# Last key tile's scores in two PSUM banks, batch 3 cut as 512 x3, 448 x3, 256, and four smaller moves at the start and the batch crossings

**Profile.** The page is one execution under the profiler, slowest core; times in us unless marked ns, Lnnn a source line. Parts: engine busy times, 40 slices in busy tenths (PEclk is TensorE's granted clock), DMA queues, the critical chain, the costliest instruction groups (busy, mean ns, idle before and its releaser), DMA issues.

```text
span 1618.9 us, 37704 instructions
## 1 busy us (share of the span) xinstructions
PE 1602.8 (99%) x15616; PEld 1539.3 (95%) x15616; DVE 1379.9 (85%) x1907; ACT 1169.9 (72%) x2014; POOL 36.3 (2%) x28
## 2 busy tenths in 40 slices
PE   9999999999999999999999999999999999999997
PEld 8999999999999999999999999999999899999996
DVE  7788888899988888889988888888998888888886
ACT  7777767677776767778776777767877666666775
POOL 5200000000000000000000000000000000000000
PEclk9999999999999999999999999999999999999999
DMA  4100000112000000012100000002110000000000
GB/s 152 44 19 13 30 18 30 52 45 65 15 30 18 30 13 19 30 52 64 48 30 13 18 30 13 30 18 69 54 43 32 13 21 26 9 32 14 16 19 29
DMA packets 29401, 53.16 MB, mean 33 GB/s; under 512 B 2736, under 2 KB 18736, under 8 KB 29232
## 3 DMA queue, kind: packets, MB, share of 16 engines
q1 hardware_dynamic: 29232, 50.76, 9.7%
HBM read 37.89 MB, written 12.85 MB: 31 GB/s over the span
## 4 chain that ended last, share of the span: by engine, by line
PE 94%; DVE 4%; ACT 1%; issue 0%; DMA 0%; SPq 0%; ACTq 0%
PE ps_av L407 49%; PE ps_h L429 16%; PE ps_y L453 15%; PE ps_s L369 13%; DVE attn_lo L719 1%; DVE attn L711 0%; ACT attn_hi L571 0%; DVE g_sb L758 0%; DVE g_sb L752 0%; PE ps_s L489 0%; DVE g_sb L744 0%; DVE x_sb L728 0%; DMA raw<-z_all 0%; DVE v_lo L796 0%; ACT attn L562 0%
## 5 line engine op out<-in xcount | busy, mean ns | idle before, releaser
L562 ACT ACTIVATE attn<-ps_s 128x448 f32<-128x448 f32 (+3 forms) x696 | 342.6, 543 | 424.2 <-PE ps_s L369 424.1
L407 PE MATMUL ps_av<-attn_hi,v_hi 64*128 64x448 f32 (+3 forms) x2744 | 546.4, 363 | 3.1 <-DVE x_sb L728 2.1
L711 DVE SCALAR_TENSOR_TENSOR attn<-ps_s,attn 128x448 f32<-128x448 f32 (+3 forms) x696 | 403.1, 619 | 162.3 <-ACT attn L562 159.5
L407 PE MATMUL ps_av<-attn_hi,v_lo 64*128 64x448 f32 (+3 forms) x2744 | 540.6, 360 | 0.1
L407 PE MATMUL ps_av<-attn_lo,v_hi 64*128 64x448 f32 (+3 forms) x2744 | 537.0, 360 | 0.0
L719 DVE TENSOR_TENSOR attn_lo<-attn,attn_hi 128x896 fp32r<-128x896 f32 (+4 forms) x364 | 386.4, 1062 | 57.2 <-ACT attn_hi L571 31.3
L407 PEld LDWEIGHTS ps_av<-attn_hi,v_hi 64*128 64x128 f32 x2744 | 388.1, 184 | 15.4 <-issue 5.0
L407 PEld LDWEIGHTS ps_av<-attn_hi,v_lo 64*128 64x128 f32 x2744 | 389.4, 184 | 10.4 <-POOL v_lo L868 1.1
L407 PEld LDWEIGHTS ps_av<-attn_lo,v_hi 64*128 64x128 f32 x2744 | 388.8, 184 | 9.6
L369 PE MATMUL ps_s<-z_mv,z_hi 64*128 64x448 f32 (+3 forms) x1388 | 343.2, 363 | 0.5 <-DVE attn L711 0.5
L571 ACT ACTIVATE attn_hi<-attn 128x896 fp32r<-128x896 f32 (+4 forms) x364 | 337.1, 926 | 0.0
(11 more groups left out here) (108 smaller groups left out, 1921.1 us busy)
## 6 DMA issues: line engine op xcount, KB each, us to landing
raw<-v_all SPq DMA_DIRECT2D x48, 256.0 KB, 2.8
u_sb<-u_win SPq DMA_DIRECT2D x21, 448.0 KB, 3.8
out<-y_sb SPq DMA_DIRECT2D x18, 448.0 KB, 3.1
z_raw<-z_win SPq DMA_DIRECT2D x21, 224.0 KB, 3.7
raw<-z_all SPq DMA_DIRECT2D x11, 256.0 KB, 3.4
u_sb<-u_win SPq DMA_DIRECT2D x5, 512.0 KB, 4.4
out<-y_sb SPq DMA_DIRECT2D x5, 512.0 KB, 2.7
raw<-w_all SPq DMA_DIRECT2D x8, 256.0 KB, 2.7
```

The costliest lines, as they stand in the source:

```text
L407: done = mm(ps_av[:, c, 0:WIDTHS[n]], v[rows, j * MODEL + c * P:j * MODEL + (c + 1) * P], a[rows, 2 * slot(n, p) + e, 0:WIDTHS[n]], start= ...
L562: act.activation(attn[:, slot(n, p), e, 0:WIDTHS[n]], scores_bank(n, p)[:, e, 0:WIDTHS[n]], ACT.Relu, scale=1.0 / SEQ / SEQ).then_inc(relu ...
L711: dve.scalar_tensor_tensor(a, scores_bank(n, p)[:, e, 0:WIDTHS[n]], 0.0, a, ALU.max, ALU.mult).then_inc(attn_ready, 1)
```

**Timings so far.**

| what | value |
|---|---|
| time, median of 3 runs | 1619.77 us (1619.52 to 1620.26) |
| the profiled execution | 1620.66 us |
| its span, first to last instruction | 1618.9 us |
| PE busy | 1602.8 us, 99% |
| DVE busy | 1379.9 us, 85% |
| ACT busy | 1169.9 us, 72% |
| POOL busy | 36.3 us, 2% |

**Reference program.**

```python
scores = (1.0 / S) * np.matmul(z, z.transpose(0, 2, 1))      # z: 4 x 3136 x 64
attn = np.maximum(scores, 0.0) ** 2
x = u * np.matmul(attn, v)                                   # u, v: 4 x 3136 x 256
h = np.maximum(x @ w_in, 0.0)                                # 256 -> 1024
conv_out = sum(conv_w[k] * hp[:, k:k + S, :] for k in range(3))   # hp: h with a row of zeros at each end
y = (h / (1.0 + np.exp(-conv_out))) @ w_out                  # 1024 -> 256
```

**Patch.**

1. The last tile's scores. `last_scores` writes hi x hi into bank 0 of `ps_s` on one half and the two mixed products into bank 1 on the other half; which half has two changes from block to block. ACT copies bank 1 (scale 1/SEQ), DVE adds bank 0 (`add_last`), and after `split_attn` of the pair before it squares the relu (`square_last`), one DVE instruction more per block. The scores of the next block's pair 0 wait for `last_added` instead of `attn_ready`.
2. Batch 3 is cut 512, 512, 512, 448, 448, 448, 256. `NARROW` is spread to step 17.
3. The first piece of z comes in one transfer, and `round_first` waits for all of it. Of the blanks, 7 stand ahead of the first scores and 3 after the third pair's.
4. `LATER_AT` puts v pieces 6 to 8 4, 1 and 2 steps later, pieces 9 to 12 of v and piece 3 of z 1 step later; `ACROSS` is one less.
5. The scores of block 1's pair 3 are issued in step 12 of block 0 instead of step 0 of block 1, into `ps_y`.
6. In block 27 ACT does the relu of `h` after `feed` instead of ahead of the scores.

```diff
-EVEN, TAPER = (448,) * 7, (512,) * 5 + (320, 256)
+EVEN, TAPER = (448,) * 7, (512,) * 3 + (448,) * 3 + (256,)
...
-            ("z", 2): 9, ("v", 6): 10, ("v", 7): 14, ("z", 3): 15, ("v", 8): 15, ("v", 9): 17, ("v", 10): 18,
-            ("v", 11): 19, ("v", 12): 20}
+            ("z", 2): 9, ("v", 6): 14, ("v", 7): 15, ("z", 3): 16, ("v", 8): 17, ("v", 9): 18, ("v", 10): 19,
+            ("v", 11): 20, ("v", 12): 21}
...
-    "gate": {5: 0, 7: 1, 9: 2, 11: 3},
-    "round": {6: 0, 8: 1, 10: 2, 12: 3},
-    "down": {8: 0, 10: 1, 12: 2, 13: 3},
-    "copy y": {14: 0},
+    "gate": {5: 0, 8: 1, 11: 2, 14: 3},
+    "round": {6: 0, 9: 1, 12: 2, 15: 3},
+    "down": {9: 0, 12: 1, 14: 2, 16: 3},
+    "copy y": {17: 0},
...
-                first = P if at == 0 else 0
-                sp.dma_start(raw[:, at % RING, first:cols], src[:, k * RAW + first:k * RAW + cols]
+                sp.dma_start(raw[:, at % RING, 0:cols], src[:, k * RAW:k * RAW + cols]
...
-            sp.dma_start(raw[:, 0, 0:P], z_all[0][:, 0:P]).then_inc(first_loaded, 16)
...
+            def last_scores(n):
+
+                cols = slice(0, WIDTHS[n])
+                tile = slice(LAST * P, PAIRS * P)
+                one, two = (UPPER, LOWER) if n % 2 == 0 else (LOWER, UPPER)
+
+                def high():
+                    mm(ps_s[:, 0, cols], z_hi[one, tile], z_mv[one, n % 2, 0, cols], start=True, stop=True
+                       ).then_inc(last_high_ready, 1)
+
+                if one == UPPER:
+                    high()
+                mm(ps_s[:, 1, cols], z_hi[two, tile], z_mv[two, n % 2, 1, cols], start=True, stop=False)
+                if one == LOWER:
+                    high()
+                mm(ps_s[:, 1, cols], z_lo[two, tile], z_mv[two, n % 2, 0, cols], start=False, stop=True
+                   ).then_inc(scores_ready, 1)
...
+            blanks(BLANKS)
             first_scores()
             for q in range(1, AHEAD):
                 scores(0, q)
+            blanks(BLANKS_AFTER)
...
+                    following = ahead_of(n, p, AHEAD)
+                    if following and following != (1, AHEAD):
+                        scores(*following)
+                    if (n, p) == (0, LAST):
+                        scores(1, AHEAD)
...
+            def add_last(n):
+
+                dve.wait_ge(relu_ready, n * TILES + TILES)
+                dve.wait_ge(last_high_ready, n + 1)
+                a = attn[:, slot(n, LAST), 0, 0:WIDTHS[n]]
+                dve.scalar_tensor_tensor(a, ps_s[:, 0, 0:WIDTHS[n]], 1.0 / SEQ, a, ALU.mult, ALU.add
+                                         ).then_inc(last_added, 1)
+
+            def square_last(n):
+                dve.wait_ge(last_added, n + 1)
+                a = attn[:, slot(n, LAST), 0, 0:WIDTHS[n]]
+                dve.scalar_tensor_tensor(a, a, 0.0, a, ALU.max, ALU.mult).then_inc(attn_ready, 1)
...
-                dve.wait_ge(first_loaded, 16)
+                dve.wait_ge(piece_loaded[0], 16)
```

More of the change, by code:

```diff
@@ L63 @@
 BEFORE_STORE = RING + 4
-ACROSS = NL - 1
+ACROSS = NL - 2
 def order_of(b):
@@ L118 @@
 WINDOW_AT = 3
-BLANKS = 8
+BLANKS = 7
+BLANKS_AFTER = 3
 def program(nc, z_win, z_all, v_all, u_win, w_all, conv_w, out):
@@ L165, in program @@
         z_loaded = sem("z_loaded")
-        first_loaded = sem("first_loaded")
         first_rounded = sem("first_rounded")
@@ L180, in program @@
         attn_ready = sem("attn_ready")
+        last_high_ready = sem("last_high_ready")
+        last_added = sem("last_added")
         attn_rounded = sem("attn_rounded")
@@ L273, in scores_bank @@
         def scores_bank(n, p):
-            return (ps_s, ps_h, ps_y)[p] if n == 0 and p < AHEAD else ps_s
+            if n == 0 and p < AHEAD:
+                return (ps_s, ps_h, ps_y)[p]
+            return ps_y if (n, p) == (1, AHEAD) else ps_s
         def first_due(n, p):
@@ L360, in scores @@
                     pe.wait_ge(piece_split, place(b, "z", p // ZPAIRS) + 1)
+                if p == 0 and n > 0:
+                    pe.wait_ge(last_added, n)
                 if n == 0 and p == AHEAD:
                     pe.wait_ge(attn_ready, 2)
-                elif n > 0 or p > AHEAD:
+                elif (n, p) == (1, AHEAD):
+                    pe.wait_ge(attn_ready, 2 * AHEAD)
+                elif p > 0 and (n > 0 or p > AHEAD):
                     pe.wait_ge(attn_ready, n * TILES + 2 * p)
                 at = p * P
+                if p == LAST:
+                    last_scores(n)
+                    return
                 for k, (w, z) in enumerate(((z_hi, 1), (z_lo, 0), (z_hi, 0))):
@@ L372, in scores, with blanks @@
                             done.then_inc(scores_ready, 1)
+            def blanks(k):
+                for _ in range(k):
+                    for rows, c in ((UPPER, 0), (LOWER, 1)):
+                        mm(ps_av[:, c, 0:EVEN[0]], x_hi[rows, 0, 0:P], x_hi[rows, 0, 0:EVEN[0]], start=True, stop=True)
             def first_scores():
@@ L508, in _ @@
             pe.wait_ge(blank_ready, 1)
-            for _ in range(BLANKS):
-                for rows, c in ((UPPER, 0), (LOWER, 1)):
-                    mm(ps_av[:, c, 0:EVEN[0]], x_hi[rows, 0, 0:P], x_hi[rows, 0, 0:EVEN[0]], start=True, stop=True)
+            blanks(BLANKS)
             first_scores()
@@ L518, in _ @@
                     middle(n, p)
-                    if ahead_of(n, p, AHEAD):
-                        scores(*ahead_of(n, p, AHEAD))
+                    following = ahead_of(n, p, AHEAD)
[3 more added lines that the diff above has]
+                        scores(1, AHEAD)
                     if p < LAST:
@@ L549, in round_piece @@
                     act.wait_ge(scores_ready, tiles_through(n, z_pairs(k)[-1]))
+                    if z_pairs(k)[-1] == LAST:
+                        act.wait_ge(last_high_ready, n + 1)
                 if b > 0 and kind == "v":
@@ L561, in relu_scores @@
                         act.wait_ge(attn_split, pair_before(n, p, 3) + 1)
+                    if p == LAST:
+                        act.activation(attn[:, slot(n, p), 0, 0:WIDTHS[n]], ps_s[:, 1, 0:WIDTHS[n]], ACT.Copy,
+                                       scale=1.0 / SEQ).then_inc(relu_ready, 1)
+                        return
                     act.activation(attn[:, slot(n, p), e, 0:WIDTHS[n]], scores_bank(n, p)[:, e, 0:WIDTHS[n]], ACT.Relu,
@@ L664, in step @@
                 feed(n, p)
+                if n == BLOCKS - 1:
+                    relu_pairs(n, p)
                 if p == WINDOW_AT and n + 1 < BLOCKS:
@@ L812, in step @@
                     gate_by_u(n)
-                if ahead_of(n, p, AHEAD):
-                    multiply(*ahead_of(n, p, AHEAD))
+                following = ahead_of(n, p, AHEAD)
+                if following and following[1] == LAST:
+                    add_last(following[0])
+                elif following:
+                    multiply(*following)
                 if ahead_of(n, p, AHEAD - 1):
                     split_attn(*ahead_of(n, p, AHEAD - 1))
+                if following and following[1] == LAST:
+                    square_last(following[0])
                 if p == LAST:
```

2 lines of the change are left out of this document (removed), and 10 rows, old and new, of the table NARROW.

**Outcome.** The edit saved 1.1% of the run time.

The changed kernel takes **1602.77 us** (median of 4 runs, 1602.35 to 1603.29); the kernel before, on the same chip, 1620.01 us (1619.52 to 1623.47). The ratio is 0.9889, with a 95% interval from 0.9872 to 0.9906. The forecast was 1603.3. The profiled execution took 1603.29 us, its span is 1601.5 us where it was 1618.9: 17.4 us less, against a sum of 16.5.

A forecast was written before the change was run, and what follows sets the result against it. PE bounds the kernel (busy 99%, 94% of the chain), paced by `UPPER`'s 282 slots per block; 7.1 + 2.4 + 6.0 - 0.5 + 1.3 + 0.25 = 16.5 us off 1619.77 gives 1603.3, range 1599 to 1611.

The forecast's parts named there:

- The last tile: Each block's last scores: dividing three matmuls between alternating halves saves 1.5 slots per block; 7.1 us gained, 3 to 8.4.
- Batch 3 and the end of block 27: New widths in batch 3 gain 2.4 us; block 26's down projection moved behind block 27's attention, with shorter waits, 6.0.
- Blocks 24 to 26 take 56.3 each: Sign in batch 3: each of the three blocks of 448 columns should take 56.3 us.
- The last stretch, 0.5 lost: Behind block 27's `up`: DVE's added work makes a splitting 1.5 us later; 0.5 us lost, 0.3 gained to 2.5 lost.
- with PE idle less, at 2.4 GHz: Behind block 27's `up`: four down projections start later but run at 2.4 GHz, formerly 1.2 for 3 us.
- The start: Before block 1: z's first piece in one transfer gains 0.3 us, the ten blanks 1.0; together 1.3, -0.5 to 2.3.
- The moved pair: Block 1's beginning: three score slots done during the wait for x, less a new gap in step 0; 0.25 us gained, 0 to 0.6.
- Batch beginnings: Three batch beginnings: a v piece's splitting leaves DVE's queue ahead of x, the square enters; 0 us, -1 to +1.
- Program order: Rival: halves can't pass each other by a slot, so the last tile gives 4.4 us instead of 7.1; 1606.0 us, 15%.
- That the end is DVE's: Rival: DVE's added 5.5 us all lie on the last chain, giving back 3.05 and 2 more; 1608.5 us, 10%.
- No gain from the last tile: Rival: the second bank's detour (sum, square, two semaphores for one) costs what it gives; 1610.4 us, 4%.
- DVE late in every block: Rival: the square's 0.62 returns as 1.24 and the next block's `attend` waits 0.9 us, 27 times; 1627 us, 5%.

The follow-up runs named there:

- the first experiment: The changed kernel with the last tile's two mixed products always on the lower half, sides no longer changing from block to block: 1605.61 us, ratio 0.9911.
- the second: The changed kernel with the old last tile: three score matmuls on the upper half in one bank, no sum, no square: 1610.01 us, ratio 0.9939.

**Why the prediction was right, point by point.**

*The last tile, 7.1.* Right in size (7.2 by the times, 6.2 by the trace from block 1 on), and the mechanism is the one argued: the halves pass each other, rows 707.33 and 707.38. The period was forecast at 56.27 to 56.35; it is 56.27 over blocks 9 to 12, 56.32 with block 8 and 56.35 over blocks 2 to 5. The 0.05 taken off per block for lost lead was a guess, and in blocks 9 to 12 nothing is lost; over blocks 2 to 20 the gain is 5.3 us where 19 times 1.5 slots are 5.7, 0.02 per block. The share that hangs on the change of sides is smaller than the 2.9 expected of it in the trace, 2.0, so most of the term is the one slot that the division gives without any change of sides.

*Batch 3 and the end of block 27, 2.4 and 6.0.* Together 8.4, measured 8.6 ahead of `up` by the cut alone on the kernel before. The last-tile share comes on top: from block 21 to `up` the kernel after has 10.8 us less where some 10 were said. Divided by the old cut with the new table, 4.0 belong to the cut and the other 4.6 to the table. That the terms were drawn otherwise has a plain reason: of the 3.05 for the moved down projection, 1.3 exist only because block 26 has 448 columns (24 slots of 0.2006 instead of 0.147), which the text had booked under the spread. Not foreseen was how much worse the new widths are without the spread: 12.6 us by the medians, 9.8 by the traces, in part for waits for the relu of `h` on ACT that the trace before did not have. "Blocks 24 to 26 take 56.3 each" was wrong as a sign: they take 59.1, 57.0 and 55.6, since a block carries the projections of the one before it, block 24 those of a 512-column block, and 26 takes up the scores of the 256-column one.

*The last stretch, 0.5 lost.* This is the term that was too small: 1.6 lost, inside the range of 2.5. Timeline of PE, its wait, its work behind it at a clock of 0.50, and the first down projection of block 27 (`up` at 1576.98), and then DVE's splitting for this one:

```profile
1587.12 0.48 PE L521 MATMUL ps_y<-v_hi,w_hi 128*128 128x448 f32 x1 [1.83 <-DVE v_lo L818]
...
1590.25 0.57 PE L521 MATMUL ps_y<-v_hi,w_hi 128*128 128x448 f32 x1
...
1591.49 0.36 PE L521 MATMUL ps_s<-v_hi,w_hi 128*128 128x258 f32 x1
```

```profile
1589.18 0.69 DVE L818 TENSOR_TENSOR v_lo<-attn,v_hi 128x516 fp32r<-128x516 f32 x1
```

The splitting is done 12.9 us behind `up`, 1.5 us later than PE's 11.4 of the earlier trace rows, just as forecast. PE takes it up only at 14.5, because a wait that was not in the sum, 1.83 us for the splitting of block 26's last product, stands ahead of the last down projection of block 26, and its 12 matmuls then take 4.4 us in place of 2.4. So "with PE idle less, at 2.4 GHz" is the step that failed in this execution. The experiments divide the 1.6 lost: 1.1 is DVE's chain with the wider operations of block 26, which is there at any clock, and 0.4 to 0.5 is the clock.

*The start, 1.3.* 2.5 by the trace, over the good end of 2.3, of which up to 0.9 is that this trace has the earliest first attention matmul of ten. The transfer was mis-sized: the whole piece of z was there at 3.96, not at 4.7, and the chain behind it came earlier too, pair 1's scores at 5.64 where they were at 6.71.

```profile
3.96 0.23 DVE L856 CAST z_hi<-raw 128x128 fp32r<-128x128 f32 x1 [2.59 <-DMA raw<-z_all]
...
5.64 0.67 PE L378 MATMUL ps_h<-z_mv,z_hi 64*128 64x448 f32 x2
...
9.14 0.67 PE L439 MATMUL ps_av<-attn_hi,v_hi 64*128 64x448 f32 x4 [0.72 <-ACT attn_hi L611]
...
10.69 0.36 PE L378 MATMUL ps_s<-z_mv,z_hi 64*128 64x448 f32 x2
10.88 0.37 PE L378 MATMUL ps_s<-z_mv,z_lo 64*128 64x448 f32 x2
```

The slots at 11 us are 0.2 apart, as said, and the late blanks go with it: they don't raise the clock, which is at 1.00 from 7.26 on, ahead of them, but without them PE idled 2.73 us and the clock fell (in one trace). That part was 1.0 in the sum and 1.4 to 1.55 in the traces. How much of the start's gain is in the medians stays open: undoing all of it cost 0.9 by the median, undoing the blanks 1.5.

*The moved pair, 0.25.* 0.23 by the traces. PE waits 0.88 for x where it was 1.50, and step 0 pays as described: from 50.39 to the second pass at 51.92 are six slots, 1.20, and 0.33 more:

```profile
50.39 0.68 PE L439 MATMUL ps_av<-attn_hi,v_hi 64*128 64x448 f32 x4 [0.88 <-DVE x_sb L781]
...
51.92 0.68 PE L439 MATMUL ps_av<-attn_hi,v_hi 64*128 64x448 f32 x4
```

*Batch beginnings, 0.* Right in sum, 0.24 us beyond a slot against 0.34. It is two effects that cancel: with the pieces where they were each beginning would have cost 0.57 more. The reason given holds: the square came in, the splitting of a piece went out.

*The rivals.* Program order fell with the first experiment. That the end is DVE's fell by half: the last stretch is DVE's, but only 1.1 of the 5.5 us added to DVE reached the end at a full clock. No gain from the last tile fell with the second. DVE late in every block is the one to keep: it does not occur, since the square's 0.6 is covered, but the cover ends where the text put it. It said that more than 0.76 uncovered decides; added work of 0.66 cost 0.02 per block and 1.98 cost 1.22, a cover of 0.76 if it is paid once for once. The agreement is largely luck: the wait falls on the scores and not on `attend`, and the loss comes back once, not twice, as the text had it.

*The sum.* 16.5 was forecast, 17.4 is the difference of the spans and 17.2 that of the medians. The terms are not each as good: the start brought 1.2 more than said and the last stretch cost 1.1 more, and that these two cancel is luck.

What stays open is a part of the sizes: medians of the experiments lie up to 1 us above what their traces place (for the pieces 2.7 against 1.7), and nothing in the traces tells where that would be.
